# Splitting the mixing weights in SBUF in every batch instead of keeping a split copy in DRAM, with the vector and scalar work of the MLP dealt out anew

### Which function is being tuned?

```python
def reference(**kwargs):
    x = _attn_ref(q, k, v, a_re, a_im)      # gated linear recurrence, 4 x 8 x 768 x 48
    x = x.transpose(0, 2, 1, 3).reshape(4, 768, 384)
    x = _moe_ref(x, U, V, w_ch1, w_ch2)     # low-rank token mix, then an MLP 384 -> 1536 -> 384
    return _moe2_ref(x, w_theta, w_tok_r, w_tok_i, w_ch)

def _moe_ref(x, U, V, w_ch1, w_ch2):
    u = x + (x.transpose(0, 2, 1) @ U @ V).transpose(0, 2, 1)
    return u + np.maximum(u @ w_ch1, 0.0) @ w_ch2

def _moe2_ref(x, w_theta, w_tok_r, w_tok_i, w_ch):
    theta = x @ w_theta
    zr, zi = x * np.cos(theta), x * np.sin(theta)
    y = np.einsum('ts,bsd->btd', w_tok_r, zr) + np.einsum('ts,bsd->btd', w_tok_i, zi)   # "mixing", 768 x 768
    u = x + y
    return u + np.maximum(u @ w_ch, 0.0)
```

### Which lines change?

The DRAM copy goes. Each block of the mixing weights is loaded raw in every batch (384 KB instead of 768 KB), into the low half of its slot or into a buffer that is free just then (`scale`, `out_sb`, `qk`); ACT copies it rounded into the slot's high half, POOL subtracts. Blocks 0 to 3 are split at the end of the MLP (ACT in steps 19, 20, 21, 23), the others during the mixing. ACT's and DVE's work for the next batch is dealt out otherwise over the steps of the MLP: the phases of one chunk in each of the steps 13 to 18 instead of in 13, 14, 16, 17, 19, 20; the first two decays and the gains after the mixing work instead of in steps 8, 10 and 13; `hidden_rest` ahead of `add_u` at n = F; on PE, the wait for x2 bank by bank, and one of the `u_rows` pairs behind `down`.

```diff
-    w_tok_split = nc.dram_tensor("w_tok_split", [2 * C, P, 2, S], F32)
+        def tok_raw(m):
+            if m < 4 or m == TOK - 2:
+                return m % 4, tok_low[m % 4][:, :]
+            if m == TOK - 1:
+                return 7, qk[:, 0:S]
+            if m % 3 == 0:
+                return 6, out_sb.rearrange("p i t -> p (i t)")
+            return 3 + m % 3, scale[:, m % 3 - 1, :, :, :].rearrange("p i j t -> p (i j t)")
-        trig_at = {F + 1 + c + c // 2: c for c in range(C)}
+        turn_at = {F + 1 + c: c for c in range(C)}
+        tok_at = (2 * F - 5, 2 * F - 4, 2 * F - 3, 2 * F - 1)
@@ sync: batch
-                if b == 0:
-                    load_raw(0)
-                    load_raw(1)
-                    for k in range(HALVES):
-                        keep_tok(k)
...
-                load_tok(b, 2)
-                load_tok(b, 3)
-                if not last:
-                    gains_to_rows(b_next)
-                for m in range(4, 2 * C):
-                    s, j = (m - 4) // 2, (m - 4) % 2
-                    sp.wait_ge(s_mix.sem, s_mix.at(b, max(mixed(s), 2 * s + j + 1)))
+                for m in range(2, 7):
+                    load_tok(b, m)
+                if not last:
+                    load_a_last(b_next)
+                    sp.wait_ge(s_tan.sem, s_tan.at(b_next, C))
+                    sp.wait_ge(s_quot.sem, s_quot.at(b_next, C))
+                load_tok(b, 0)
+                load_tok(b, 1)
+                for m in range(7, TOK - 2):
+                    sp.wait_ge(s_tok_lo.sem, s_tok_lo.at(b, m - 2))
                     load_tok(b, m)
+                sp.wait_ge(s_mix.sem, s_mix.at(b, TOK - 5))
+                load_tok(b, TOK - 2)
+                sp.wait_ge(s_theta.sem, s_theta.at(b, C))
+                load_tok(b, TOK - 1)
@@ gpsimd
+            def tok_rest(b, m):
+                pool.wait_ge(s_tok_hi.sem, s_tok_hi.at(b, m + 1))
+                g.tensor_tensor(tok[:, m % 4, 1, :], tok_raw(m)[1], tok[:, m % 4, 0, :].bitcast(F32), ALU.subtract)\
                     .then_inc(s_tok_lo.sem, 1)
@@ gpsimd: batch
                 for n in range(KD):
                     x2_rest(b, n)
+                for m in range(4):
+                    tok_rest(b, m)
                 for n in range(KD, 2 * KD):
                     x2_rest(b, n)
+                for m in range(4, TOK):
+                    tok_rest(b, m)
@@ scalar
+            def tok_high(b, m):
+                home, raw = tok_raw(m)
+                act.wait_ge(s_raw_in[home].sem, s_raw_in[home].at(b, tok_homes[:m + 1].count(home)))
+                if m >= 4:
+                    act.wait_ge(s_mix.sem, s_mix.at(b, max(2, m - 3)))
+                a.activation(tok[:, m % 4, 0, :], raw, ACT.Copy).then_inc(s_tok_hi.sem, 1)
@@ scalar: batch
-                        if n == F - 4:
-                            decays(b_next, 0)
-                        if n == F - 2:
-                            decays(b_next, 1)
-                        if n in trig_at:
-                            half_angle(b_next, trig_at[n])
-                        if n - 2 in trig_at:
-                            sin_cos(b_next, trig_at[n - 2])
-                    if b == 0:
-                        tok_high(n)
-                    if F < n <= F + KD:
-                        x2_high(b, n - F - 1)
+                    if F + 1 < n <= F + 1 + KD:
+                        x2_high(b, n - F - 2)
+                    if not last:
+                        if n in turn_at:
+                            half_angle(b_next, turn_at[n])
+                        if n - 3 in turn_at:
+                            sin_cos(b_next, turn_at[n - 3])
+                    if n in tok_at:
+                        tok_high(b, tok_at.index(n))
...
                 for s in range(2, C):
                     angles(b, s)
                     z_high(b, s)
+                    tok_high(b, 2 * s)
+                    tok_high(b, 2 * s + 1)
                 if not last:
                     nc.scalar.preload_act_table_set("natural_log_exp_and_others")
+                    gains(b_next)
+                    decays(b_next, 0)
+                    decays(b_next, 1)
@@ vector: batch
                 for n in range(2 * F):
+                    hidden_rest(b, n)
                     if n == F:
                         add_u(b, 0)
-                    hidden_rest(b, n)
...
-                    if n in trig_at:
-                        sum_turns(b_next, trig_at[n])
-                    if n - 1 in trig_at:
-                        reduce_phase(b_next, trig_at[n - 1])
+                    if n - 2 in turn_at:
+                        reduce_phase(b_next, turn_at[n - 2])
+                    if n - 1 in turn_at:
+                        sum_turns(b_next, turn_at[n - 1])
@@ tensor: down
-                if f == 0 and half == 1:
-                    pe.wait_ge(s_x2.sem, s_x2.at(b, KD))
                 for m in range(KD):
+                    if f == 0 and half == 1:
+                        pe.wait_ge(s_x2.sem, s_x2.at(b, m + 1))
@@ tensor: mix
-                    pe.wait_ge(s_tok_in[m % 4].sem, s_tok_in[m % 4].at(b, m // 4 + 1))
+                    pe.wait_ge(s_tok_lo.sem, s_tok_lo.at(b, m + 1))
@@ tensor: batch
-                        for i in range(KD, 2 * KD):
+                        for i in range(KD, 2 * KD - 1):
                             u_rows(b, i)
                             u_mixed(b, i)
                     down(b, n)
+                    if n == F - 3:
+                        u_rows(b, 2 * KD - 1)
+                        u_mixed(b, 2 * KD - 1)
```

More of the change, by code:

```diff
@@ L91, in token_mixer_program @@
         qk_in = [stream[:, at * D:(at + 2) * D].rearrange("p (i j t) -> p i j t", i=G, j=2) for at in (0, 2)]
-        tok_raw = stream[:, 10 * D:12 * D].rearrange("p (i t) -> p i t", i=2)
-        tok_part = nc.alloc_sbuf_tensor_at("tok_part", [P, 2, 2, N2], F32R, offset=stream_at + 12 * D * 4)
         tok = nc.alloc_sbuf_tensor_at("tok", [P, 4, 2, S], F32R, offset=stream_at)
@@ L132, in token_mixer_program @@
         STAGED = 2 * PIECES + KD
-        HALVES = 4 * C
+        TOK = 2 * C
+        tok_low = [nc.alloc_sbuf_tensor_at(f"tok_low{i}", [P, S], F32, offset=stream_at + (2 * i + 1) * S * 4)
+                   for i in range(4)]
+        def tok_raw(m):
[6 more added lines that the diff above has]
+            return 3 + m % 3, scale[:, m % 3 - 1, :, :, :].rearrange("p i j t -> p (i j t)")
+        tok_homes = [tok_raw(m)[0] for m in range(TOK)]
         def a_pair(b, c):
@@ L183, in token_mixer_program @@
         s_scaled = sem("s_scaled", 0)
[L184 to L188, removed]
+        s_raw_in = [sem(f"s_raw_in{i}", tok_homes.count(i), 16) for i in range(8)]
+        s_tok_hi = sem("s_tok_hi", TOK)
+        s_tok_lo = sem("s_tok_lo", TOK)
         s_v3 = sem("s_v3", 0)
@@ L335, in load_tok @@
             def load_tok(b, m):
[L337 to L351, removed]
+                home, raw = tok_raw(m)
+                sp.dma_start(raw, w_tok[m, :, :]).then_inc(s_raw_in[home].sem, 16)
             def load_piece(n):
@@ L377, in load_a_last @@
                 load_a(b, C - 1)
-            def load_tok_pair(b, last):
-                if not last:
[L382 to L385, removed]
             def batch(b, last):
@@ L400, in batch @@
                         load_a(b_next, c)
+                sp.wait_ge(s_Q.sem, s_Q.at(b, C))
                 sp.wait_ge(s_yt.sem, s_yt.at(b, C))
-                if b == 0:
-                    load_raw(0)
-                    load_raw(1)
-                    for k in range(HALVES):
-                        keep_tok(k)
[L407 to L418, removed]
-                load_tok(b, 2)
-                load_tok(b, 3)
-                if not last:
-                    gains_to_rows(b_next)
-                for m in range(4, 2 * C):
-                    s, j = (m - 4) // 2, (m - 4) % 2
-                    sp.wait_ge(s_mix.sem, s_mix.at(b, max(mixed(s), 2 * s + j + 1)))
+                for m in range(2, 7):
+                    load_tok(b, m)
+                if not last:
+                    load_a_last(b_next)
[5 more added lines that the diff above has]
+                    sp.wait_ge(s_tok_lo.sem, s_tok_lo.at(b, m - 2))
                     load_tok(b, m)
+                sp.wait_ge(s_mix.sem, s_mix.at(b, TOK - 5))
+                load_tok(b, TOK - 2)
+                sp.wait_ge(s_theta.sem, s_theta.at(b, C))
+                load_tok(b, TOK - 1)
                 if not last:
@@ L430, in batch @@
                     load_qk(b_next, 1)
+                    gains_to_rows(b_next)
                     to_rows(b_next, 0)
@@ L514, in quotients @@
                         squares(b, c + 3)
-                    if b == 1:
-                        tok_rest(2 * c)
                     quotient(b, c)
-                    if b == 1:
-                        tok_rest(2 * c + 1)
             def split(n):
@@ L565, in batch @@
```

(34 more changed lines are left out.)

### What did one profiled run look like?

One profiled execution on the slowest core, in us unless ns is written; L12 is line 12 of the kernel. 1 busy time (PEld: TensorE's weight loads), 2 busy tenths in 40 slices (PEclk: granted clock), 3 DMA queues, 4 the chain that ended last, 5 costly groups with the idle time before them and its releaser, 6 DMA issues.

```text
span 820.6 us, 13068 instructions
## 1 busy us (share of the span) xinstructions
PE 713.8 (87%) x4944; PEld 684.3 (83%) x4944; DVE 497.6 (61%) x896; ACT 381.9 (47%) x875; POOL 174.5 (21%) x169
## 2 busy tenths in 40 slices
PE   0005989788999998999999998999999998999998
PEld 0005879778999888989999888999999888999998
DVE  6986937656746765757747756756747742222544
ACT  5854847736423445845423545845423542222321
POOL 7230656473200014230100024130100001020100
PEclk9999999899999999999999999999999999999999
DMA  9506545536566771022165860021165833000351
GB/s 318 181 0 173 149 133 171 166 105 216 191 234 189 213 208 43 1 78 78 37 233 174 228 196 20 1 98 59 52 219 173 240 99 144 1 1 1 116 193 58
DMA packets 52718, 106.49 MB, mean 130 GB/s; under 512 B 9552, under 2 KB 33360, under 8 KB 52656
## 3 DMA queue, kind: packets, MB, share of 16 engines
q1 hardware_dynamic: 52656, 105.66, 40.7%
HBM read 72.55 MB, written 14.16 MB: 106 GB/s over the span
## 4 chain that ended last, share of the span: by engine, by line
PE 68%; DVE 15%; ACT 8%; issue 4%; DMA 3%; SPq 1%; POOL 0%; ACTq 0%; DVEq 0%
PE bank L1146 65%; DVE logr L859 2%; DMA stream<-in_w_tok 1%; ACT scale L637 1%; DVE phasor L905 1%; DVE hT L1050 1%; DVE phasor L896 1%; DVE phasor L909 1%; DVE phasor L903 1%; DVE stream L915 1%; ACT hT L691 1%; PE bank L1307 1%; PE bank L1156 1%; DVE logr L855 1%; PE bank L1186 1%
## 5 line engine op out<-in xcount | busy, mean ns | idle before, releaser
L1146 PE MATMUL bank<-hT,w_sb 128*128 128x384 f32 x864 | 168.1, 341 | 9.5 <-DVE hT L1050 9.5
L1146 PE MATMUL bank<-uT,w_sb 128*128 128x384 f32 x864 | 167.3, 341 | 3.4 <-DVE uT L1044 3.4
L1146 PEld LDWEIGHTS bank<-hT,w_sb 128*128 128x128 f32 x864 | 152.0, 190 | 14.2 <-DVE hT L1050 14.0
L1146 PE MATMUL bank<-tok,z 128*128 128x384 f32 x864 | 157.7, 337 | 0.0
L1146 PEld LDWEIGHTS bank<-uT,w_sb 128*128 128x128 f32 x864 | 153.6, 192 | 4.6 <-DVE uT L1044 3.4
L1146 PEld LDWEIGHTS bank<-tok,z 128*128 128x128 f32 x864 | 149.5, 188 | 0.0
L1050 DVE SCALAR_TENSOR_TENSOR hT<-bank,hT 128x384 fp32r<-128x384 f32 x96 | 53.0, 554 | 78.7 <-ACT hT L691 78.7
L691 ACT ACTIVATE hT<-bank 128x384 fp32r<-128x384 f32 x96 | 46.1, 480 | 81.3 <-PE bank L1146 81.2
L1156 PE MATMUL bank<-ident,stream 128*128 128x128 f32 x72 | 10.5, 285 | 65.4 <-DVE stream L926 65.4
L1156 PEld LDWEIGHTS bank<-ident,stream 128*128 128x128 f32 x72 | 8.7, 147 | 65.5 <-issue 65.4
L545 POOL TENSOR_TENSOR xs<-x_sb,xs 128x384 fp32r<-128x384 f32 x24 | 27.2, 1146 | 140.9 <-ACT xs L708 140.9
(11 more groups left out here) (136 smaller groups left out, 1221.3 us busy)
## 6 DMA issues: line engine op xcount, KB each, us to landing
tok<-w_tok_split SPq DMA_DIRECT2D x48, 768.0 KB, 4.5
stream<-in_qk SPq DMA_DIRECT2D x24, 384.0 KB, 3.9
w_tok_split<-tok_part SPq DMA_DIRECT2D x24, 384.0 KB, 3.0
stream<-in_a SPq DMA_DIRECT2D x19, 384.0 KB, 4.6
w_raw<-in_w SPq DMA_DIRECT2D x12, 384.0 KB, 7.0
stream<-in_w_tok SPq DMA_DIRECT2D x24, 192.0 KB, 3.0
region<-stream SPq DMA_DIRECT2D x16, 256.0 KB, 3.5
region<-qk SPq DMA_DIRECT2D x16, 256.0 KB, 3.5
```

Of the source, the lines that this page charges most:

```text
L1146: return t.matmul(o, lhsT, rhs, start=start, stop=stop, is_transpose=turned)
```

### How long did it take before?

| what | value |
|---|---|
| time, median of 3 runs | 825.09 us |
| the profiled execution: its own time, its span | 822.3 us, 820.6 us |
| PE busy, share of the span | 713.8 us, 87% |
| DVE, ACT, POOL busy | 497.6, 381.9, 174.5 us |
| PE, chain of work that ended last | 68% of the span |
| PE waits in 118 to 205 us (batch 0's MLP) | 11.9 us |
| PE waits for uT and hT in 305 to 400 us (batch 1's MLP) | 3.3 us |
| granted PE clock, 150 to 160, 160 to 170, 200 to 210 us | 0.84, 0.82, 0.83 |
| granted PE clock, ten stretches of 10 us from 310 us on (batch 1's MLP) | 1.00 in each |

### What did the forecast say?

The prediction took PE to bound the kernel and summed 825.1 - 14 (batch 0's MLP) - 2 (new order) + 1 (splitting in the mixing) = 810 us, with a range of 804 to 817 us.

### What happened to the run time?

Run time went down by 2.8%.

The kernel after takes 801.16 us (median of 4 runs, 799.94 to 803.58) against 825.0 us before: a ratio of 0.9715, with a 95% interval from 0.9688 to 0.9742, 23.8 us less. The forecast was 810 us with 804 to 817 us as its range, so the direction held and the size did not. The profiled execution after took 800.7 us (span 799.0 us), the one before 822.3 us (span 820.6 us).

The account below looks back on a forecast made before the run.

Parts of the forecast that it names:

- the worth of the new order: In the MLPs of batches 1 and 2: the new order of DVE and ACT saves perhaps 1 us of waits each.
- PE bounds the kernel: Whole kernel: only PE's waiting and lower-clock time can be won; batch 0 loses 14.9 us, 11.9 us of it MLP waits.
- Batch 0 becomes like batch 1 was: Batch 0's MLP: with the copy's work and stores taken out, it becomes like batch 1's, about 14 us less.
- The phases in six steps running: In the MLP steps: phases in six consecutive steps leave DVE little slack, counted against the new order's gain; no separate size.
- Splitting in the mixing: In the mixing: 12 more ACT copies and POOL subtractions per batch, about 2.3 us each, cost at most 1 us in all.
- The slower way: Mixing and MLP tails: 32 blocks expose 0.6 us each, four tails stall 1.5 us each; 834 us; chance of slower 0.04.

### Why was the prediction wrong: the right way, and the worth of the new order mis-sized?

The change made the kernel 23.8 us faster (825.0 to 801.16 us) where 15 us had been forecast. **The main cause of the gain is that PE no longer waits for what ACT and DVE owe it in the MLP: its waits for the MLP's split input (uT) and split hidden parts (hT) fell from 20.7 to 3.4 us.** Two things did that: most of the splitting left batch 0's MLP, and the work of ACT, DVE and PE in all MLPs got a better order. With the splitting alone left out of the old kernel it took 811.3 us (13.0 us less); with the new order alone, splitting and DRAM copy kept, 807.8 us (16.5 us less); with the weights split in every batch but the old order 808.7 us. Both together give less than the sum, since in batch 0 they relieve the same engines. **The step that failed is the worth of the new order.** The sum had it at 2 us, for batches 1 and 2 alone; taken on top of the kernel without the splitting (811.3 us), the whole change gave another 10.1 us, though the mixings grew by 1.9 us.

Point by point:

- *PE bounds the kernel, and its waits and low clock in batch 0's MLP are to be won.* Right. That MLP fell from 100.6 to 82.0 us; PE's 11.9 us of waits in it became 0.9 us, the two stretches at the lower clock behind its longest waits (5.1 us lost) are gone, and it was spared the start at the lower clock (1.6 us), which is chance. That is 17.7 of the 18.6 us.
- *Batch 0 becomes like batch 1 was, about 14 us less.* For the splitting alone this was well sized: 13.0 us measured. It failed as the size of all that batch 0 could gain, since batch 1's 85.4 us was no floor. Batch 1 had waits of its own, and batch 3, which prepares no next batch, showed 83.5 us in the same trace. With the new order batch 0 came down to 82.0 us: 18.6 us less (17.0 us at equal clock at the start).
- *The new order spares batches 1 and 2 perhaps 1 us each.* This is the term that was most mis-sized. Their two MLPs fell by 2.0 and 3.6 us in the profiles; with equal clock at the start by 3.5 us each. The old trace pointed there: 3.3 us of waits for uT and hT in batch 1, of which 0.8 us stayed. Batch 3, 1.6 us shorter, had no term either. And the order's worth in batch 0, 8.6 us even beside the splitting, was not in the sum at all.
- *The phases in six steps running leave DVE little slack.* No cost of theirs is seen: PE waits for no hidden part. Putting the phases back in the old steps, and with them the rounding copies of the MLP's output one step earlier on ACT, cost 6.7 us; batch 0's MLP was 5.5 us longer. There POOL's 5.6 us of channel weights stretched DVE's operations, ACT stood 4.8 us behind them with a hidden part queued, and PE waited 2.7 us for that and then ran at the lower clock for a while (1.7 us lost). What counts is less the sum of work per step than what stands ahead of a hidden part in an engine's order.
- *Splitting in the mixing costs no more than 1 us, with POOL at 2.3 us a block and slots free three blocks ahead.* The direction was right and the bound too low: POOL took 1.92 us, less than twice the shorter subtraction, but the four mixings grew by 1.9 us. All of it was one wait that asks for blocks 10 and 11 together; with a wait per block they are back at 45.2 us each.
- *The slower way: splitting as the pace of the mixing, 834 us.* It did not come, but it lies within a factor of two of POOL's time. With every subtraction done twice each mixing grew by 5 to 7 us and the kernel took 829.3 us.

In the profiled executions (822.3 and 800.7 us) the sum is: batch 0's MLP -18.6 us, batches 1 to 3 -5.6 us, mixing +1.9 us, the rest +0.7 us, together -21.6 us. The forecast had -14, -2, +1. The other 2 us of the timed difference are that the profiled run of before was one of its faster ones.

How much of the new order's worth lies in which part, undone one at a time from the kernel after: the order of `add_u` (which makes the MLP's output x2) and `hidden_rest` on DVE, with PE's waits for x2, 1.8 us, the last `u_rows` behind `down` 3.7 us, the phases' steps with the x2 copies 6.7 us. They sum to 12.2 us, more than the 7.6 us that undoing all of them cost. Most of that gap is the clock: by span times mean granted clock (an estimate) undoing all of them cost 11.0 us, and the parts 3.0, 3.1 and 6.1 us. Differences of 1 to 2 us among them are as large as the chance of an MLP's beginning at the lower clock. The old phase steps alone hurt batch 0 more (87.5 us at equal clock at the start) than all of the old order does (85.7 us). The traces show the difference in one place: with the old steps alone PE waits 2.7 us at a stretch and the granted clock is 0.57 behind it (1.7 us lost); with all of the old order its waits there are 0.5 and 0.7 us and the clock stays at 1.00.

### What carries over to other kernels?

- To size what a stage can gain, compare it with the least waiting instance in the trace and add that instance's own waits; a neighbour that shares the fault is no floor. The difference of two instances hides what is common to both. Here the neighbour's 85.4 us became 81.9 us.
- In an in-order engine, ask of each piece of side work what it can be made to wait for, and what that the bottleneck needs is queued behind it. The order alone was worth 16.5 us here, and leaving out the splitting 13.0 us.
- After a change, look for the one wait that groups two producers, and for work that can fill a wait on the bottleneck: these two small edits made 791.7 us of 801.2 us, about half of it the waits themselves (4.5 us) and the rest, by estimate, time at the lower clock.
- Before a difference of a few us is put down to an edit, look at each run's mean granted clock: two runs of one and the same kernel here lie 3 us apart with 0.996 and 1.000.

### What did the runs show of the hardware?

- A DVE operation that reads and writes SBUF alone and starts under a POOL subtraction of 768 columns can last until about its end: 2.09 us instead of 0.56 us (a scalar_tensor_tensor with two SBUF inputs), 2.03 us instead of 0.35 us (a tensor_scalar). The hidden parts, which read one input from PSUM, kept to 0.53 to 0.56 us in all 96 of the kernel after. The Trainium skill ("GPSIMD Engine Reference", Key points) says that the two engines share their SBUF interfaces and that DVE instructions with two SBUF inputs or in a 2-port mode contend. For the operation with two SBUF inputs the trace agrees, and shows the size; whether the tensor_scalar runs in a 2-port mode no run here shows.
- After the short waits for Z and uT (1.2 and 0.8 to 0.9 us) some MLPs began at the lower clock of 1.2 GHz and some did not, in one and the same kernel: 6.5 us or 4.9 us for the first 27 products. With part of the wait for Z filled, two, one and one of four MLPs still began so in three profiled executions; of the twelve timed runs of these three versions four show a mean granted clock of 1.000, where no run of the kernel after is above 0.994.
- Behind single waits of 2.3 to 5.1 us in the middle of steady work the granted clock fell too: to 0.50 in 158 to 162 us of the kernel before, behind a wait of 5.1 us, and to 0.57 in 244 to 252 us of the kernel with doubled subtractions, behind one of 4.7 us.
